# Routing in two phases beside the dense stage, and a last dense step that multiplies tile by tile

## The chip, the cores and the metric

One core of a Trainium2 chip runs the kernel. The metric is the device time of one execution in microseconds (us). Five engines work side by side, each on its own queue of instructions, and wait for each other by semaphores: TensorE (PE in the rows; PEld is its weight load), VectorE (DVE), ScalarE (ACT), GpSimd (POOL) and SyncE (SP), which only issues transfers.

## The reference

Attention with a hash mask (2 x 768 tokens, 8 heads of 64) feeds a dense two-layer block and then a routed block of 8 experts. What comes behind the attention is what matters here:

```python
h = x @ w_in                                  # x 1536 x 512, w_in 512 x 2048
g = h * np.clip(h + 3.0, 0.0, 6.0) / 6.0
x1 = g @ w_out                                # 1536 x 512
logits = x1 @ w_gate + np.log1p(np.exp(x1 @ w_noise)) * noise    # 1536 x 8
top2 = np.argpartition(-logits, 2, axis=1)[:, :2]
top2_w = softmax of the two chosen logits
for e in range(8):                            # each token goes through its two experts
    for k in range(2):
        mask = top2[:, k] == e
        out[mask] += top2_w[mask, k, None] * (np.maximum(x1[mask] @ w1[e], 0) @ w2[e])
```

## The kernel before

All float32 products are made of rounded parts: each operand is split into a high and a low part, and a product is high x high, high x low and low x high, so three matmuls. The 1536 tokens are 12 tiles of 128.

**Attention** fills the first part (lines 735 to 774, 892 to 908, 1143 to 1180, 1498 to 1522), a loop over pairs of heads. While it runs, SyncE fills the table `x_sorted` in DRAM with empty rows (`fill`, line 483).

**Dense stage** (`over_moe1`, line 368): three groups of four tiles, each group with 16 steps over slices of 128 of the 2048 hidden features, 48 steps in all. In every group steps 0 to 5 and 14, 15 are written out and the others are a hardware loop over pairs. A step of TensorE is `up(n + 1)`, 12 matmuls of 512 columns, then `down(n)`, 12 more: for each of the four tiles (banks 0 to 3) the two products with the high part of g, then, behind a wait for `g_low`, the four with its low part (lines 1200 to 1216). ScalarE in a step rounds the next wi and wo (`high_wi`, `high_wo`), makes relu of the up product and rounds g (`relu`, `high_g`). VectorE in a step makes the low part of wi (`low_wi(n + 2)`), of wo (`low_wo(n + 1)`), then `hard_swish(n + 1)` and `low_g(n + 1)`; anything more in the step stands behind these on its queue (line 1569). SyncE loads wi and wo two steps ahead (line 576). GpSimd has nothing to do in this stage.

At the start of a group ScalarE and VectorE save the four tiles of the group before to `x1_all` (`save_x1`, two tiles each), and in steps 2 to 5 TensorE turns one tile each (`x1_transpose`), multiplies it with the gate weights (`gate`), and VectorE copies the 16 logits (`copy_gate`). So the logits of the first eight tiles exist after step 5 of the last group. The last group's four tiles have no next group: behind the last `down` all four are saved, turned (`last_transpose`, line 1250) and multiplied (`last_gate`).

**Routing** follows, for all 12 tiles at once (lines 1597 to 1690), 96 columns for 12 tiles x 8 experts: log1p(exp) with the help of ScalarE (lines 990 to 995), the two largest of each token (`max`, `max_index`), masks of the lower and the higher chosen expert, weights, and slots. A token's slot in expert e is 400 e plus its rank among the tokens of e. The ranks come from TensorE (lines 1279 to 1286) as products of masks with a triangle and with ones, in banks 0 and 1. Tokens past 400 of an expert go to overflow tiles, up to OVT, that each engine runs at the end if there are any. Nearly every instruction of the chain is a `link`: the next waits until it is written.

GpSimd then writes the rows of each tile to `x_sorted` by an indirect DMA, 12 for the lower expert, and, behind the load of expert 0's rows, 12 for the higher one (lines 779 to 789). SyncE waits for all twelve low writes, loads the rows of expert 0 (`load_rows`, line 564), and later those of each next expert.

**Expert stage** (lines 1341 to 1374): expert by expert, rows turned, up, relu, down, turned back, scaled, and added to the output rows by gather and scatter of GpSimd.

Of the kernel before, what the change touches and what calls it, by code (L numbers as in the profile page):

```python
# [13 lines left out]
P = 128  # L14
# [7 lines left out]
def build(nc, q_in, k_in, v_in, proj, w_in, w_out, w_gates, noise, w1, w2, out):  # L22
    PAIRS, _, S = q_in.shape
    B, D, NBITS = noise.shape[1], P // 2, 6
# [21 lines left out]
    OVT = 18  # L46
# [15 lines left out]
    with ctx:  # L62
# [20 lines left out]
        noise_sb = sb("noise_sb", [P, B, SC, NE])  # L83
# [25 lines left out]
        blocks, incl, first_f, base_f = (sb(f"b{i}", [P, NE]) for i in range(4))  # L109
        delta = sb("delta", [P, NE])  # L110
        past = g_sp
# [145 lines left out]
        gate_copied = sem("gate_copied")  # L257
        last_x1T_ready = sem("last_x1T_ready")
# [125 lines left out]
        def tile_of(group, j):  # L384

            return (j // 2) * SC + 2 * group + j % 2
# [244 lines left out]
        def _(pool):  # L631
# [11 lines left out]
            nc.gpsimd.iota(jump_i, pattern=[[-CAP, NE]], base=OV0 - CAP, channel_multiplier=0)  # L643
            nc.gpsimd.iota(token_i, pattern=[[S, B], [1, SC]], base=0, channel_multiplier=SC)
            nc.gpsimd.iota(step_i, pattern=[[P, NT]], base=CAP, channel_multiplier=0).then_inc(ident_ready, 1)
# [130 lines left out]
            pool.wait_ge(zero_filled, 16 * 2 * BODIES)  # L776
            pool.wait_ge(x1_act, NT // 2)
            pool.wait_ge(x1_dve, NT // 2)
            pool.wait_ge(slots_ready, 1)
            for t in range(NT):  # L780
                nc.gpsimd.indirect_dma_start(  # L781
                    out=x_sorted, out_offset=bass.IndirectOffsetOnAxis(ap=sl_lo[:, t:t + 1], axis=0),
                    in_=x1_all[:, t, :], in_offset=None, bounds_check=SLOTS - 1).then_inc(low_scattered, 16)
            pool.wait_ge(slots_ready, 2)
            pool.wait_ge(xs_loaded, 32)
            for t in range(NT):
                nc.gpsimd.indirect_dma_start(
                    out=x_sorted, out_offset=bass.IndirectOffsetOnAxis(ap=sl_hi[:, t:t + 1], axis=0),
                    in_=x1_all[:, t, :], in_offset=None, bounds_check=SLOTS - 1).then_inc(high_scattered, 16)
# [43 lines left out]
        def _(act):  # L833
# [23 lines left out]
            def load_small():  # L857
                act.dma_start(wg_sb, w_gates).then_inc(small_loaded, 16)
                act.dma_start(noise_sb, noise).then_inc(small_loaded, 16)
# [82 lines left out]
            def save_x1(group):  # L942

                act.wait_ge(down_ready, (group + 1) * FCH)
                for j in range(GT // 2):
                    nc.scalar.activation(x1_all[:, tile_of(group, j), 0:DM], banks[:, j, :], ACT.Copy,
                                         scale=1.0 / 6.0).then_inc(x1_act, 1)

            def copy_x1T(n):
# [3 lines left out]
                nc.scalar.copy(x1T, banks[:, 4, :]).then_inc(x1T_copied, 1)  # L953

# [12 lines left out]
            def moe1_step(n, f, group, i):  # L967
# [11 lines left out]
                if (group, f) in FIRST_SPLITS:  # L979
                    high_piece(FIRST_SPLITS[group, f])  # L980

# [8 lines left out]
            act.wait_ge(gate_abs, 1)  # L990
            nc.scalar.activation(g_e, g_az, ACT.Exp, scale=-1.0).then_inc(gate_exp, 1)
            act.wait_ge(gate_u, 1)
            nc.scalar.activation(g_l, g_u, ACT.Ln).then_inc(gate_ln, 1)
            act.wait_ge(top_dif, 1)
            nc.scalar.activation(ex, dif, ACT.Exp).then_inc(top_exp, 1)
# [54 lines left out]
        def _(pe):  # L1050
# [149 lines left out]
            def down(n, i, f):  # L1200
# [3 lines left out]
                first, last = f == 0, f == FCH - 1  # L1204
                if first and isinstance(n, int) and n == 0:
# [28 lines left out]

            pe.wait_ge(small_loaded, 32)
# [11 lines left out]

            over_moe1(pe, moe1_step)

            def last_transpose(n):  # L1250
                j, bank, _ = LAST_TILES[n]
# [5 lines left out]

            def last_gate(n):
# [5 lines left out]
            pe.wait_ge(x1T_copied, (GROUPS - 1) * GT)  # L1264
            pe.wait_ge(gate_copied, (GROUPS - 1) * GT)
            for n in range(3):
                last_transpose(n)
# [11 lines left out]
            pe.wait_ge(masks_ready, 1)  # L1279
            pe.wait_ge(ident_ready, 4)  # L1280
            mm(banks[:, 0, 0:NT * NE], upper, m_both.rearrange("p t e -> p (t e)"), start=True, stop=False)
            for t in range(NT - 1):
                later = NT - 1 - t
                mm(banks[:, 0, (t + 1) * NE:NT * NE].rearrange("p (t e) -> p t e", e=NE), ones_bf,
                   m_both[:, t:t + 1, :].to_broadcast([P, later, NE]), start=False, stop=t == NT - 2)
            products(banks[:, 1, 0:NE], [(ones_bf, m_both[:, t, :]) for t in range(NT)]).then_inc(ranks_ready, 1)
# [117 lines left out]
        def _(dve):  # L1404
# [145 lines left out]
            def save_x1(group):  # L1550

                dve.wait_ge(down_ready, (group + 1) * FCH)
                for j in range(GT // 2, GT):
                    nc.vector.tensor_scalar(x1_all[:, tile_of(group, j), 0:DM], banks[:, j, :], 1.0 / 6.0, None,
                                            ALU.mult).then_inc(x1_dve, 1)

            def copy_gate(n):
                dve.wait_ge(gate_ready, n + 1)
                nc.vector.tensor_copy(glog[:, tile_of(*divmod(n, GT)), :], banks[:, 5, 0:2 * NE]) \
                    .then_inc(gate_copied, 1)  # L1560

# [7 lines left out]
            def moe1_step(n, f, group, i):  # L1569
# [10 lines left out]
                if (group, f) in FIRST_SPLITS:  # L1580
                    low_piece(FIRST_SPLITS[group, f])

# [7 lines left out]
            for b in range(B):  # L1590
# [6 lines left out]
            dve.wait_ge(gate_copied, NT)  # L1597
            lg, z = glog[:, :, 0:NE], glog[:, :, NE:2 * NE]
            nc.vector.scalar_tensor_tensor(out=g_az[:, :, :], in0=z, scalar=-1.0, in1=z, op0=ALU.mult,
                                           op1=ALU.max).then_inc(gate_abs, 1)  # L1600
            dve.wait_ge(ident_ready, 4)
            nc.vector.tensor_copy(iota_f[:, :], iota_i[:, :])
            nc.vector.tensor_copy(base_f[:, :], base_i[:, :])
            nc.vector.tensor_copy(jump_f[:, :], jump_i[:, :])
            nc.vector.tensor_copy(x1_all[:, :, TOKEN], token_i[:, :])
            link(nc.vector.tensor_copy(step_f[:, :], step_i[:, :]))
            dve.wait_ge(gate_exp, 1)
            nc.vector.tensor_scalar(g_u[:, :, :], g_e[:, :, :], 1.0, None, ALU.add).then_inc(gate_u, 1)
            dve.wait_ge(gate_u, 1)
            link(nc.vector.scalar_tensor_tensor(out=g_c[:, :, :], in0=g_u[:, :, :], scalar=1.0, in1=g_e[:, :, :],  # L1610
                                                op0=ALU.subtract, op1=ALU.subtract))
            link(nc.vector.reciprocal(g_ru[:, :, :], g_u[:, :, :]))
            link(nc.vector.tensor_tensor(g_c[:, :, :], g_c[:, :, :], g_ru[:, :, :], ALU.mult))
            dve.wait_ge(gate_ln, 1)
# [244 lines left out]
```

## Time and profile before

| | before |
|---|---|
| three runs | 896.16 to 898.74 us, median 897.55 |
| the profiled execution | 896.07 us, its span 894.2 us |
| TensorE busy | 824.1 us, 92% |
| VectorE busy | 523.0 us, 58% |
| ScalarE busy | 433.1 us, 48% |
| GpSimd busy | 287.3 us, 32% |

Times in the rows are in us from the start of the span. The page cuts the span into 40 slices of 22.4 us; a digit is tenths, 9 being 90% or more, and PEclk is the clock granted to TensorE in tenths of 2.4 GHz. The attention ends near 263 us, the dense stage at 524.65, and the expert stage starts near 569.

### The profile page before, as it was taken

How to read it: one execution, taken by the hardware profiler on the slowest of the kernel's cores; microseconds unless marked ns; L12 is line 12 of the kernel's file. 1: busy time of each engine (PE TensorE's matmuls, PEld its weight loads, DVE VectorE, ACT ScalarE, POOL GpSimd, SP SyncE). 2: the span in 40 equal slices, each digit the busy share in tenths (PEclk: the TensorE clock that was granted, in tenths of full speed). 3: DMA queues.
4: the chain of work that ended last, by engine and by line, in shares of the span. 5: the costliest groups of instructions: out<-in, count | busy, mean ns of one | idle time of the engine just before them, and what ended most of it. 6: DMA issues, size and time to landing. Idle time of an engine off the chain costs nothing.

```text
span 894.2 us, 13786 instructions
## 1 busy us (share of the span) xinstructions
PE 824.1 (92%) x4600; PEld 760.8 (85%) x4600; DVE 523.0 (58%) x1021; ACT 433.1 (48%) x824; POOL 287.3 (32%) x369
## 2 busy tenths in 40 slices
PE   3999999999999999999999970499999999999994
PEld 2999999999978888888888860499999999999983
DVE  3999998999955447445634453246455554645520
ACT  1888888798855446444534430233343243333310
POOL 3788778886520000000000004412221413224131
PEclk7999999999999999999999995699999999999998
DMA  7797779776154344223222203674564746546020
GB/s 206 182 239 221 210 194 262 211 216 178 53 190 165 99 131 153 87 94 94 95 77 88 82 0 119 240 233 149 173 191 132 221 152 195 165 136 198 23 80 27
DMA packets 60104, 133.34 MB, mean 149 GB/s; under 512 B 9464, under 2 KB 12792, under 8 KB 60048
## 3 DMA queue, kind: packets, MB, share of 16 engines
q1 hardware_dynamic: 51552, 112.94, 42.9%
q0 software_dynamic: 7680, 18.18, 6.1%
q10 hardware_dynamic: 816, 1.50, 0.7%
q8 instruction: 32, 0.52, 0.3%
q14 instruction: 24, 0.20, 0.1%
HBM read 80.87 MB, written 27.40 MB: 121 GB/s over the span
## 4 chain that ended last, share of the span: by engine, by line
PE 90%; DMA 2%; DVE 2%; issue 1%; POOL 1%; ACTq 1%; ACT 1%; SPq 0%; POOLq 0%; DVEq 0%
PE banks L1056 80%; PE banks L1104 7%; PE banks L1310 1%; PE banks L1297 1%; POOL x_sorted L781 1%; ACTq L848 1%; DMA xs<-x_sorted 1%; DMA k_lm<-bits 0%; DMA wi_raw<-in_moe_w_in_dram 0%; DMA k_raw<-in_k_dram 0%; PE banks L1224 0%; DVE probs L1470 0%; DMA x_sorted<-x_all,sl_lo 0%; DVE pT_l L1415 0%; PE banks L1254 0%
## 5 line engine op out<-in xcount | busy, mean ns | idle before, releaser
L1056 PE MATMUL banks<-xT_h,experts 128*128 128x400 f32 x512 | 143.9, 346 | 1.2 <-DVE xT_l L1415 1.2
L1056 PE MATMUL banks<-hT_h,experts 128*128 128x400 f32 x448 | 120.1, 349 | 0.0
L781 POOL DMA_INDIRECT x_sorted<-x_all,sl_lo x12 | 12.0, 1004 | 289.0 <-DVE sl_hi L1680 285.6
L1470 DVE TENSOR_SCALAR_CACHE_REDUCE probs<-banks 128x768 f32<-128x768 f32 x96 | 91.9, 958 | 22.1 <-PE banks L1056 18.8
L800 POOL DMA_INDIRECT out_dram<-y_sb,put_at x32 | 41.4, 1293 | 187.1 <-DVE y_sb L1745 147.7
L877 ACT CAST pT_h<-banks 128x384 fp32r<-128x384 f32 x192 | 82.9, 485 | 35.3 <-PE banks L1104 35.0
L1007 ACT ACTIVATE hT_h<-banks 128x400 fp32r<-128x400 f32 x56 | 28.3, 505 | 147.8 <-PE banks L1056 147.8
L1415 DVE SCALAR_TENSOR_TENSOR pT_l<-banks,pT_h 128x384 fp32r<-128x384 f32 x192 | 97.1, 547 | 4.1 <-ACT pT_h L877 3.7
L868 ACT ACTIVATE probs<-probs,neg_max 128x768 f32<-128x768 f32 x96 | 91.2, 950 | 17.0 <-DVE probs L1470 15.4
L1056 PEld LDWEIGHTS banks<-xT_h,experts 128*128 128x128 f32 x512 | 96.0, 190 | 1.6 <-DVE xT_l L1415 1.5
L1702 DVE SCALAR_TENSOR_TENSOR hT_l<-banks,hT_h 128x400 fp32r<-128x400 f32 x56 | 32.2, 574 | 102.0 <-ACT hT_h L1007 102.0
L1056 PE MATMUL banks<-xT_l,experts 128*128 128x400 f32 x256 | 88.8, 347 | 0.0
L1548 DVE TENSOR_TENSOR experts<-stage_all,experts 128x1024 fp32r<-128x1024 f32 x64 | 78.3, 1223 | 17.8 <-ACT experts L940 17.8
L1535 DVE SCALAR_TENSOR_TENSOR g_f<-g_f,banks 128x512 f32<-128x512 f32 x48 | 33.0, 688 | 89.0 <-ACT g_f L927 89.0
L1056 PEld LDWEIGHTS banks<-hT_h,experts 128*128 128x128 f32 x448 | 81.2, 188 | 0.0
L1104 PE MATMUL banks<-ident,probs 128*128 128x128 f32 x576 | 79.9, 275 | 1.2 <-DVE pT_l L1415 1.0
L1056 PE MATMUL banks<-hT_l,experts 128*128 128x400 f32 x224 | 77.3, 345 | 0.0
L1056 PE MATMUL banks<-x0T_h,wi_h 128*128 128x512 f32 x192 | 75.5, 393 | 1.6 <-POOL x0T_l L727 1.6
L1056 PE MATMUL banks<-wo_h,g_h 128*128 128x512 f32 x192 | 75.4, 393 | 0.0
L1056 PE MATMUL banks<-wo_l,g_h 128*128 128x512 f32 x192 | 74.8, 389 | 0.0
L1056 PE MATMUL banks<-x0T_h,wi_l 128*128 128x512 f32 x192 | 74.8, 389 | 0.0
L1056 PE MATMUL banks<-x0T_l,wi_h 128*128 128x512 f32 x192 | 74.7, 389 | 0.0
(207 smaller groups left out, 1807.6 us busy)
## 6 DMA issues: line engine op xcount, KB each, us to landing
stage_all<-in_moe_w_dram SPq DMA_DIRECT2D x64, 512.0 KB, 3.9
wi_raw<-in_moe_w_in_dram SPq DMA_DIRECT2D x48, 256.0 KB, 2.9
wo_raw<-in_moe_w_out_dram SPq DMA_DIRECT2D x48, 256.0 KB, 2.7
x_sorted<-empty_row SPq DMA_DIRECT2D x7, 1548.0 KB, 6.7
xs<-x_sorted SPq DMA_DIRECT2D x16, 403.1 KB
k_hh<-k_pair_h SPq DMA_DIRECT2D x28, 192.0 KB
q_raw<-in_q_dram SPq DMA_DIRECT2D x8, 384.0 KB, 4.9
k_raw<-in_k_dram SPq DMA_DIRECT2D x8, 384.0 KB, 5.6
```

Source lines behind the costliest of these rows:

```text
L781: nc.gpsimd.indirect_dma_start(out=x_sorted, out_offset=bass.IndirectOffsetOnAxis(ap=sl_lo[:, t:t + 1], axis=0), in_=x1_all[:, t, :], in_o ...
L800: return nc.gpsimd.indirect_dma_start(out=out, out_offset=bass.IndirectOffsetOnAxis(ap=at, axis=0), in_=src, in_offset=None, bounds_check= ...
L868: nc.scalar.activation(probs[i], probs[i], ACT.Exp, bias=neg_max[:, at], scale=-1.0, accum_out=den[b][:, at]).then_inc(probs_ready, 1)
L877: nc.scalar.copy(pT_h[b][:, half * HC:(half + 1) * HC, u * P:(u + 1) * P], banks[:, TURNED + half, 0:HALF].rearrange("p (c q) -> p c q", c ...
L1007: nc.scalar.activation(hidden(n)[0], banks[:, n % 2, 0:CAP], ACT.Relu).then_inc(h_high, 1)
L1056: ins = mm(o, lhsT, rhs, start=first and n == 0, stop=last and n == len(pairs) - 1)
L1104: last = nc.tensor.transpose(banks[:, TURNED + half, i * P:(i + 1) * P], probs[g % 3][:, k0:k0 + P], ident)
L1415: return nc.vector.scalar_tensor_tensor(out=low, in0=x, scalar=scale, in1=high.bitcast(FP32), op0=ALU.mult, op1=ALU.subtract)
L1470: nc.vector.tensor_scalar(probs[i].rearrange("p (h n) -> p h n", h=2), banks[:, g % 2 * 2:g % 2 * 2 + 2, 0:HALF], MASKED, None, ALU.min, A ...
L1535: nc.vector.scalar_tensor_tensor(out=g_f[i % 2], in0=g_f[i % 2], scalar=6.0, in1=banks[:, 7 - i % 2, :], op0=ALU.min, op1=ALU.mult) \
L1548: nc.vector.tensor_tensor(low, piece[k % 4], high.bitcast(FP32), ALU.subtract).then_inc(piece_low, 1)
L1702: nc.vector.scalar_tensor_tensor(out=low, in0=banks[:, n % 2, 0:CAP], scalar=0.0, in1=high.bitcast(FP32), op0=ALU.max, op1=ALU.subtract) \
```

## The change

The three tile groups get an order by group (`tile_of`), so the first eight tiles are one range; the noise is laid out to fit. The routing is cut into functions that take a phase: phase 0 is tiles 0 to 7, phase 1 tiles 8 to 11. Phase 0 runs in steps 5 to 12 of the last dense group: one function behind each step's own work on VectorE, Exp and Ln on ScalarE in steps 6, 7 and 9, the ranks on TensorE behind step 10, in banks 4 and 5. For that the last group is written out in full instead of looping. Phase 1 runs after the dense stage as all did before. Between the phases the counts, the room left of the 400 and the overflow blocks are carried on. GpSimd writes the low and the high rows of phase 0 first, then the low ones of phase 1, and behind the load of expert 0's rows the high ones of phase 1. In the last `down` each tile gets its three products in a row and is announced by itself (`last_down`), and the transposes of two tiles stand between the others' products. OVT goes from 18 to 20.

```diff
-    OVT = 18
+    OVT = 20
...
             for group in range(GROUPS):
+                if group == GROUPS - 1:
+                    for f in range(FCH):
+                        step(group * FCH + f, f, group, f)
+                    break
                 for f in range(6):
                     step(group * FCH + f, f, group, f)
...
-            return (j // 2) * SC + 2 * group + j % 2
+            return group * GT + j
...
+        EARLY = (GROUPS - 1) * GT
+        PHASES = (slice(0, EARLY), slice(EARLY, NT))
...
+            pool.wait_ge(x1_act, EARLY // 2)
+            pool.wait_ge(x1_dve, EARLY // 2)
+            pool.wait_ge(slots_ready, 2)
+            for t in range(EARLY):
+                scatter_rows(t, sl_lo, low_scattered)
+            for t in range(EARLY):
+                scatter_rows(t, sl_hi, high_scattered)
             pool.wait_ge(x1_act, NT // 2)
             pool.wait_ge(x1_dve, NT // 2)
...
+            pool.wait_ge(slots_ready, 3)
+            for t in range(EARLY, NT):
+                scatter_rows(t, sl_lo, low_scattered)
+            pool.wait_ge(slots_ready, 4)
             pool.wait_ge(xs_loaded, 32)
...
+            for t in range(EARLY, NT):
+                scatter_rows(t, sl_hi, high_scattered)
...
                 for j in range(GT // 2):
+                    if group == GROUPS - 1:
+                        act.wait_ge(last_down, 2 * j + 1)
...
+                if group == GROUPS - 1:
+                    if f == 6:
+                        decay(0)
+                    if f == 7:
+                        soft_log(0)
+                    if f == 9:
+                        top_ratio(0)
...
+                if isinstance(n, int) and n == STEPS1 - 1:
+                    pe.wait_ge(g_low, n + 1)
+                    for at, (j, _, _) in enumerate(LAST_TILES):
+                        gh, gl = (g[i][:, j * P:(j + 1) * P] for g in (g_h, g_l2))
+                        products(banks[:, j, :], ((gh, wo_h[i]), (gh, wo_l[i]), (gl, wo_h[i])), False, True) \
+                            .then_inc(last_down, 1)
+                        if at >= 2:
+                            last_transpose(at - 2)
+                    return
...
+            def rank(phase, ranks, totals):
...
+                if group == GROUPS - 1 and f == 10:
+                    pe.wait_ge(x1T_copied, EARLY)
+                    pe.wait_ge(gate_copied, EARLY)
+                    rank(0, 4, 5)
...
-            for n in range(3):
-                last_transpose(n)
+            last_transpose(2)
...
+            rank(1, 0, 1)
...
+                link(nc.vector.tensor_tensor(excess[:, :], counts[:, :], room[:, :], ALU.subtract))
...
+                link(nc.vector.tensor_tensor(delta[:, :], delta[:, :], room[:, :], ALU.subtract))
+                link(nc.vector.tensor_tensor(delta[:, :], delta[:, :], base_f[:, :], ALU.subtract))
...
+                link(nc.vector.tensor_tensor(past[:, ts, :], rank_of, each(room, n), ALU.is_ge))
+                link(nc.vector.tensor_tensor(past[:, ts, :], past[:, ts, :], each(delta, n), ALU.mult))
...
+                if group == GROUPS - 1:
+                    if f == 5:
+                        tables()
+                        magnitude(0)
+                    if f == 6:
+                        log_terms(0)
+                    if f == 7:
+                        noisy_gates(0)
+                    if f == 8:
+                        top_two(0)
+                    if f == 9:
+                        choice_masks(0)
+                    if f == 10:
+                        weights(0)
+                    if f == 11:
+                        slots(0, 4, 5)
+                    if f == 12:
+                        overflow_table(0)
```

The functions `tables`, `magnitude`, `log_terms`, `noisy_gates`, `top_two`, `choice_masks`, `weights`, `slots` and `overflow_table` hold the instructions of lines 1597 to 1690, each on the tiles of its phase (`ts`). `tables` holds the conversions of lines 1602 to 1606 and runs once. `slots` has the added lines shown; the table of overflow tiles of phase 0 is kept and added to that of phase 1.

## Rows read from the trace of the kernel before

**Rows 1.** The page, part 2: TensorE's granted clock in 40 slices.
```profile
PEclk7999999999999999999999995699999999999998
```
**Rows 2.** List of waits, TensorE, 500 to 700 us: total, times, longest.
```profile
PE banks L1297 <- DMA xs<-x_sorted: 28.9, 1, 28.9
PE banks L1281 <- DVE m_both L1640: 7.9, 1, 7.9
```
**Rows 3.** Chain of waits, 480 to 580 us: start, length, what.
```profile
479.98 44.67 PE banks L1056 x197
...
524.67 0.60 ACT x_all L946
...
525.41 1.96 PE banks L1254 x16
527.37 3.56 PE banks L1056 x32
...
534.81 0.92 DVE top_v L1624 x12
...
535.76 1.73 DVE top_i L1627 x13
...
559.07 2.99 DMA x_sorted<-x_all,sl_lo
...
562.45 6.28 DMA xs<-x_sorted
```
**Rows 4.** Timeline of VectorE in the routing: start, length, line, operation, tiles.
```profile
531.35 0.26 DVE L1599 SCALAR_TENSOR_TENSOR g<-glog 128x96 f32<-128x96 f32 x1
...
532.02 0.21 DVE L1608 TENSOR_SCALAR g<-g 128x96 f32<-128x96 f32 x1
...
532.56 0.75 DVE L1612 RECIPROCAL g<-g 128x96 f32<-128x96 f32 x1
533.35 0.26 DVE L1613 TENSOR_TENSOR g<-g 128x96 f32<-128x96 f32 x1
533.64 0.26 DVE L1615 TENSOR_TENSOR g<-g 128x96 f32<-128x96 f32 x1
...
539.21 0.17 DVE L1646 TENSOR_TENSOR t<-t 128x12 f32<-128x12 f32 x1
539.41 0.17 DVE L1647 TENSOR_TENSOR t<-t 128x12 f32<-128x12 f32 x1
...
543.39 0.17 DVE L1679 CAST sl_lo<-sl_lo_f 128x12 uint32<-128x12 f32 x1
```
**Rows 5.** Timeline of ScalarE, 531 to 534 us.
```profile
531.94 1.28 ACT L993 ACT_TABLE_LOAD   x1
533.23 0.28 ACT L993 ACTIVATE g<-g 128x96 f32<-128x96 f32 x1
```
**Rows 6.** Timeline of GpSimd: first and fourth low write, longest gather of expert stage.
```profile
544.65 1.23 POOL L781 DMA_INDIRECT x_sorted<-x_all,sl_lo  x1 [285.63 <-DVE sl_hi L1680]
...
548.77 0.98 POOL L781 DMA_INDIRECT x_sorted<-x_all,sl_lo  x1 [0.31 <-issue]
...
708.77 2.13 POOL L795 DMA_INDIRECT prev<-out_dram,put_at  x1 [0.30 <-issue]
```
**Rows 7.** Timeline of VectorE in the dense stage's last steps.
```profile
505.01 0.69 DVE L1415 SCALAR_TENSOR_TENSOR g_l<-g_f,g_h 128x512 fp32r<-128x512 f32 x1 [0.69 <-ACT g_h L933]
505.62 0.68 DVE L1415 SCALAR_TENSOR_TENSOR wi_l<-wi_raw,wi_h 128x512 fp32r<-128x512 f32 x1
...
509.07 0.69 DVE L1535 SCALAR_TENSOR_TENSOR g_f<-g_f,banks 128x512 f32<-128x512 f32 x1 [2.04 <-ACT g_f L927]
...
521.33 0.69 DVE L1415 SCALAR_TENSOR_TENSOR g_l<-g_f,g_h 128x512 fp32r<-128x512 f32 x1 [0.69 <-ACT g_h L933]
```
**Rows 8.** Timeline of TensorE: first matmul of the last down, and ranks.
```profile
521.75 0.39 PE L1056 MATMUL banks<-wo_h,g_h 128*128 128x512 f32 x1
...
538.86 0.66 PE L1284 MATMUL banks<-m_both,ones_bf 128*128 128x88 bf16 x11
```

More of the change, by code:

```diff
@@ L108, in build @@
         counts = sb("counts", [P, NE])
-        blocks, incl, first_f, base_f = (sb(f"b{i}", [P, NE]) for i in range(4))
+        blocks, incl, first_f, base_f, excess, held, room, start_f = (sb(f"b{i}", [P, NE]) for i in range(8))
         delta = sb("delta", [P, NE])
+        te_part = sb("te_part", [P, OVT])
         past = g_sp
@@ L987, in _ @@
                 nc.scalar.copy(buffer, banks[:, bank, :]).then_inc(last_x1T_act, 1)
[L990 to L995, printed above, removed]
+            decay(1)
+            soft_log(1)
+            top_ratio(1)
             def x_high(e, c):
@@ L1233, in gate @@
                     .then_inc(gate_ready, 1)
+            def rank(phase, ranks, totals):
+                ts = PHASES[phase]
+                first, n = ts.start, ts.stop - ts.start
+                pe.wait_ge(masks_ready, phase + 1)
+                pe.wait_ge(ident_ready, 4)
+                mm(banks[:, ranks, 0:n * NE], upper, m_both[:, ts, :].rearrange("p t e -> p (t e)"), start=True, stop=False)
+                for t in range(n - 1):
+                    later = n - 1 - t
+                    mm(banks[:, ranks, (t + 1) * NE:n * NE].rearrange("p (t e) -> p t e", e=NE), ones_bf,
+                       m_both[:, first + t:first + t + 1, :].to_broadcast([P, later, NE]), start=False, stop=t == n - 2)
+                products(banks[:, totals, 0:NE], [(ones_bf, m_both[:, first + t, :]) for t in range(n)]) \
+                    .then_inc(ranks_ready, 1)
             pe.wait_ge(small_loaded, 32)
@@ L1276, in _ @@
             last_gate(3)
[L1279 to L1286, printed above, removed]
+            rank(1, 0, 1)
             def x_transpose(e, c):
@@ new lines, in top_two @@
+            def top_two(phase):
+                ts = PHASES[phase]
+                for t in range(ts.start, ts.stop):
+                    last = nc.vector.max(top_v[:, t, :], noisy[:, t, :])
+                link(last)
+                for t in range(ts.start, ts.stop):
+                    last = nc.vector.max_index(top_i[:, t, :], top_v[:, t, :], noisy[:, t, :])
+                nc.vector.tensor_tensor(dif[:, ts], top_v[:, ts, 1], top_v[:, ts, 0], ALU.subtract).then_inc(top_dif, 1)
+                link(last)
+                link(nc.vector.tensor_copy(top_f[:, ts, :], top_i[:, ts, 0:2]))
@@ L1581, in moe1_step @@
                     low_piece(FIRST_SPLITS[group, f])
+                if group == GROUPS - 1:
+                    if f == 5:
[15 more added lines that the diff above has]
+                        overflow_table(0)
             over_moe1(dve, moe1_step)
@@ L1594, in _ @@
                     .then_inc(gate_copied, 2)
[L1597 to L1611, printed above, removed]
@@ L1690, in _ @@
-            nc.vector.tensor_scalar(tile_expert[:, :], te_f[:, :], -1.0, None, ALU.add).then_inc(tables_ready, 1)
+            magnitude(1)
+            log_terms(1)
+            noisy_gates(1)
+            top_two(1)
+            choice_masks(1)
+            weights(1)
+            slots(1, 0, 1)
+            overflow_table(1)
             def x_low(e, c):
```

234 lines of the change are left out of this document (142 added, 92 removed).

## The prediction

> **What bounds the kernel now.** I read the page's 40 slices first. The granted clock stays at the 2.4 GHz level except around one hole in the middle, where it drops to the 1.2 GHz level [rows 1]. The list of TensorE's waits says what the hole is: 28.9 us waiting for the rows of expert 0 and 7.9 us waiting for the masks of the routing; the rest is small [rows 2]. The chain of waits gives the order [rows 3]. The dense stage runs without a gap up to 524.65 (197 matmuls in 44.67 us, 0.227 us each). Then come the saves, 16 transposes, the gates (they end at 530.93), about 12.5 us of short chained VectorE instructions, twelve indirect writes by GpSimd, 3.0 us until the last has landed, and a row load of 6.3 us. On both sides of the hole TensorE is the bound. So work inside the hole costs its full length, and work moved beside the dense stage costs nothing as long as the engine that takes it has room and TensorE is fed in time.
>
> **1. Twelve scatters become four.** GpSimd's timeline shows the first low write at 544.65 and the fourth at 548.77 [rows 6]; the twelfth starts at 559.07 [rows 3]. From the fourth to the twelfth is 10.30 us, eight times 1.29. Landing counts from the last start: 2.99 us now, and I keep that; bounds 2.5 and 3.5, since fewer transfers are in flight. **Minus 10.3 us.** The twelve high writes come after the row load and no wait of TensorE names them [rows 2], so having four there is worth nothing.
>
> **2. The chain of VectorE works on 4 tiles instead of 12.** From its timeline [rows 4]: a chained instruction on 96 columns repeats after 0.29 us (533.35 to 533.64), one on 12 columns after 0.20 us (539.21 to 539.41). In a line, that makes 0.22 for 32 columns and 0.255 for 64. The reciprocal on 96 takes 0.79 (532.56 to 533.35); with the same fixed part I estimate 0.40 on 32.
> - Magnitude, Exp, 1+e: 0.67 now (531.35 to 532.02). The table conversions between them leave, and what stays is 0.20 + 0.04 + 0.22 + 0.03 = 0.49. Minus 0.2.
> - To the first use of Ln: 1.62 now. VectorE's own part shrinks to 0.20 + 0.22 + 0.40 + 0.22 = 1.04. ScalarE must load a table for Ln: 1.28 us from 531.94, Ln itself from 533.23 [rows 5]. That was just hidden (Ln ends 0.13 before it is used) and now ends last: 0.02 + 1.28 + 0.01 + 0.22 = 1.53 after Exp ends, against the 1.72 of now. Minus 0.2: half a microsecond of the shorter chain is lost to a new wait.
> - Four more chained steps, 0.07 each: minus 0.3.
> - Maxima 0.92 for twelve, 1.73 for their indices [rows 3]; a third of it stays. Minus 1.7.
> - Masks and weights: minus 0.3. The ranks, now 1 + 3 + 4 matmuls instead of 24, stay hidden behind the weights.
> - Slots: five instructions more (excess, two on delta, the comparison split in two; plus 1.0 us), the rest shorter (minus 0.65). Plus 0.36.
>
> Sum **minus 2.3 us**; bounds minus 1.5 (if every instruction kept 0.27) and minus 2.8. The second table load, for the last Exp, begins when Ln ends and takes 1.28 us, while VectorE needs 1.9 us to the difference: hidden.
>
> A rule that speaks against this: after Ln's table load the row shows the activation 0.01 us behind it [rows 5]. The Trainium skill (ScalarE: Activation LUTs, What ACT_TABLE_LOAD costs) puts a drain of 1.38 us beside each load. Here, with no cover left, that would take 1.4 us off the gain.
>
> **3. Last step tile by tile.** The last 12 down matmuls start at 521.75 [rows 8]. The last low part of g is written from 521.33 for 0.69 us, to 522.02 [rows 7]. Before, the matmuls on it came 1.8 us later; now the third matmul of the first tile needs it and the wait stands ahead of all, so TensorE stands still for 0.3 us. From 522.06: 12 x 0.227 = 2.7 and 16 transposes of 0.11 (1.96 us for 16 as the chain has them, 1.8 to the gates' start) = 1.8, the saves and copies lying beside them except for 0.1 at the fourth tile. Gates start at 526.7 instead of 527.2 (3.56 before 530.93) [rows 3]. **Minus 0.5 us**, bounds 0 and minus 1: little, because the transposes are on TensorE all the same and only the 0.6 us save and the later ones go under matmuls.
>
> **4. Ranks of the first eight tiles, in the dense stage.** 1 + 7 + 8 = 16 small matmuls behind step 10. Eleven of the same kind took 0.66 us [rows 8] at the lower clock level [rows 1], 0.06 each. Sixteen: 1.0 at that rate, 0.5 at the upper level. **Plus 0.5 us**, bounds 0.3 and 1.0. Its masks are made at the end of step 9, 4.5 us earlier, so it doesn't wait.
>
> **5. The early half, beside the dense stage.** A step is 24 matmuls, 5.44 us. VectorE has four instructions of 0.69 in it [rows 7], so 2.7 us are free. I added up the blocks with the steps above on 64 columns: 0.9, 1.3, 1.9 (with 0.85 waiting for Ln's table), 2.1, 0.9, 1.6, 3.9, 1.7, in all 14.3 us in eight steps. Only slots(0), 3.9 us, exceeds the free time. It comes behind the low part of g that ends at 505.70. Queued behind it on VectorE is the low part of wi, which starts at 505.62 now [rows 7] and would end at 505.70 + 3.85 + 0.69 = 510.2. TensorE wants it at 524.65 - 2.72 - 2 x 5.44 = 511.05. Slack 0.8 us, so nothing; 0.2 us more in each of its 20 instructions would cost TensorE about 3 us, and I keep up to 1 us in the range. Next after it is hard_swish: its 509.07 [rows 7] becomes 510.9, g_high follows 1.4 later at 512.3, needed at 513.8. ScalarE's table loads (1.28) fit into the wait for the up product, which for VectorE is 2.04 us ahead of hard_swish [rows 7] and for ScalarE, one instruction earlier, about as long. Unrolling takes nothing from TensorE, whose looped steps have no gap [rows 3]. SyncE's queue keeps its order. OVT 20 fills two more tiles of zeros in the attention stage and adds no overflow pass, since the same tokens choose the same experts: nothing.
>
> GpSimd is idle in the dense stage. Its slots are ready at about 509.6, so sixteen scatters of 1.29 run from 510.7 to 531.3. A scatter beside VectorE's two-input work can be longer: in the expert stage one gather took 2.13 us [rows 6]. The late slots are written at 543.39 - 2.3 = 541.1; the early scatters have 30 us, 1.9 us each. The loads of wi and wo beside them are issued two steps ahead of their use (lines 576 to 584), so a landing later by some us is hidden.
>
> **Sum**: -10.3 - 2.3 - 0.5 + 0.5 = -12.6; I take **-12.5 us**. The profiled run has a span of 894.2 and took 896.07, with 1.9 outside. It becomes 883.6, span 881.7. The median of the runs before is 1.5 above it, so against the median I forecast 897.55 - 12.5 = **885.05 us**.
>
> **The rivals.**
> - *The early scatters drag.* For: the 2.13 row. Sixteen of 2.13 + 0.30 end at 549.6; four late ones start there, 3.9 to the last, 3.0 to land: 556.5 instead of 562.05. Gain 5.5: 892.0. Against: that row is the longest of the whole expert stage; writes with VectorE quiet take 0.98 [rows 6], and all sixteen would have to be that long. A page knows this as a rule: the Trainium skill (SBUF — State Buffer, SBUF: two separate sides) has GpSimd shut out of a shared port pair while VectorE holds it, with 3.1 us for a small transfer. An estimate with that page's figure: 16 x 3.1 from 510.7 is 560.3, and the rows then come 5 us later than now, 902.7.
> - *A drain behind the table load* in the late chain: 1.4 us less gain, 886.5. The row speaks against it.
> - *No room in the dense pipeline* (slower): the routing doesn't run beside it but pushes TensorE by its full length, since each block stands ahead of the low part of the next wi. 14.3 us of VectorE plus two loads and three activations of ScalarE, 3.4 us: 885.05 + 17.7 = 902.7. It decides once more than 12.5 of these 17.7 us reach TensorE. Against: 2.7 us free in each step, and 5 us from the low part of wi to its use.
> - *The early slots aren't early* (slower): GpSimd does the sixteen first in any case. Were they to start with the late slots at 541.1, the last late low would start at 566 instead of 559.1: 904. They hurt only if they start after about 534; for now they are due at 510.
> - *The end of the hole isn't GpSimd's issue* but the moving of the data, which is the same in all: within 0.3% of now. Against: the idle time between two writes is 0.30 us, put down to issue and not to a transfer [rows 6], and the landing behind the twelfth is only 3 us.
>
> **How the numbers follow.** Chances: forecast 0.84, drag 0.05, drain 0.02, no room 0.04, not early 0.02, data-bound 0.03. Bounds of the forecast: best -10.8 - 2.8 - 1.0 + 0.3 = -14.3, 883.3; worst -9.8 - 1.5 + 1.0 + 1.0 = -9.3, 888.3. Medians scatter by 1.3 us to either side (896.16 to 898.74), so I widen it to 882.0 to 889.5. It leaves out drag and the slower rivals. About 0.3% (2.7 us) is what a measurement of this kernel can tell from no change. Faster by more: 0.84 + 0.05 + 0.02 = 0.91; within: 0.03; slower: 0.06.
>
> **What would show each step right or wrong.** Step 1: four scatters between the last slot and the row load, 1.29 apart. Step 2: from the gates' end to the slots' write 10.2 us instead of 12.5, with VectorE waiting some 0.5 for Ln. Step 3: a wait of about 0.3 for the low part of g in front of the last down. Step 4: 16 short matmuls within 0.9 us at the upper clock. Step 5: no wait of TensorE for VectorE in the last group; sixteen scatters ended before 541. A wait for wi in steps 12 and 13, or GpSimd still in its early scatters when the late slots are written, would make the prediction wrong.

## The result, and the profile after

The changed kernel takes 887.39 us in the median of four runs (884.78 to 888.51), against 897.51 before: ratio 0.9883, 95% interval 0.9858 to 0.9909. That is 10.1 us, where 12.5 were forecast (885.05). The profiled execution took 887.32 us, its span is 885.3, against 896.07 and 894.2: 8.8 us less. Two rows of the page, part 1 and the granted clock of part 2, which answers to [rows 1]:

```profile
PE 826.5 (93%) x4600; PEld 762.0 (86%) x4600; DVE 532.3 (60%) x1083; ACT 436.1 (49%) x829; POOL 285.8 (32%) x369
...
PEclk9999999999999999999999996699999999999997
```

The hole in the clock is still there. TensorE's waits of 263 to 700 us, which answer to [rows 2]:

```profile
PE banks L1358 <- DMA xs<-x_sorted: 18.9, 1, 18.9
PE banks L1290 <- DVE m_both L1690: 5.6, 1, 5.6
...
PE banks L1096 <- DVE g_l L1476: 0.3, 1, 0.3
```

The first two lost 10.0 and 2.3 us; the third is the new wait of step 3. No wait for VectorE stands in the steps that carry the early routing (steps 5 to 12). The chain of waits from the early ranks (L1293) to the landed rows, which answers to [rows 3]:

```profile
503.36 0.16 PE banks L1293 x7
...
525.89 2.32 PE banks L1096 x9
...
530.84 3.56 PE banks L1096 x32
...
535.31 1.28 ACT L984
...
536.61 0.24 ACT g L984
...
537.84 0.38 DVE top_v L1674 x4
...
538.25 0.65 DVE top_i L1677 x5
...
549.70 2.80 DMA x_sorted<-x_all,sl_lo
...
552.89 6.29 DMA xs<-x_sorted
```

The second row is the last down, the third the gates. The table load for Ln (L984) now is a link of the chain; before it was beside it. GpSimd's timeline, which answers to [rows 6] (in the first row below the early low writes begin, the third is the last early high one, then the first late one):

```profile
514.34 1.23 POOL L788 DMA_INDIRECT x_sorted<-x_all,sl_lo  x1 [252.31 <-issue]
515.87 1.42 POOL L788 DMA_INDIRECT x_sorted<-x_all,sl_lo  x1 [0.30 <-issue]
...
534.81 0.98 POOL L788 DMA_INDIRECT x_sorted<-x_all,sl_hi  x1 [0.30 <-issue]
545.85 0.98 POOL L788 DMA_INDIRECT x_sorted<-x_all,sl_lo  x1 [10.06 <-DVE sl_hi L1736]
```

Sixteen early writes end at 535.8, ten microseconds before the first late one.

From the gates' end to the landed rows of expert 0 the kernel before took 568.74 - 530.93 = 37.81 us, the changed one 559.18 - 534.40 = 24.78: **13.0 us less**, a little more than forecast. But the gates end 3.47 us later than before, and the expert stage is 0.66 us longer. So the question is not what the routing brought, but what stands ahead of it.

**Where the 3.5 us are.** Most of them arise before the dense stage has done a step. The chain of waits at the end of the attention, before:

```profile
245.83 4.01 DMA wi_raw<-in_moe_w_in_dram
...
250.99 1.08 POOL x0T_l L727
...
252.21 9.81 PE banks L1056 x42
```

and after:

```profile
246.03 5.36 DMA wi_raw<-in_moe_w_in_dram
...
252.51 1.10 POOL x0T_l L737
...
253.75 8.44 PE banks L1096 x29
```

The first load of wi is issued 0.2 us later and then takes 1.35 us longer to land; ScalarE, whose next copy in its queue waits for it, stands ahead of GpSimd's `low_x0`, and that ahead of TensorE. TensorE starts 1.54 us later. Then it runs slower. A row of the table by stretches (length, busy of PE, PEld, DVE, ACT, POOL, granted clock, share of DMA, GB/s) for 254 to 256 us, before:

```profile
254.00:256.00 2.00, 2.00 (x11) 1.64 (x10) 0.17 (x2) 0.69 (x1) 0.00 (x0) 1.00 0.43 103
```

and after:

```profile
254.00:256.00 2.00, 2.00 (x7) 1.54 (x7) 1.22 (x3) 0.28 (x1) 0.00 (x0) 0.62 0.10 24
```

Seven matmuls instead of eleven in 2 us: the clock is at its lower level, 1.2 GHz, for most of them. The first down product starts at 260.89 instead of 257.77, 3.12 us later, 1.54 by the start and 1.58 by the clock. What SyncE issues shortly ahead of that load is the last fill of `x_sorted`. The list of DMA issues from 225 to 256 us, before:

```profile
x_sorted<-empty_row SPq DMA_DIRECT2D x1, 258.0 KB, 2.6
```

and after:

```profile
x_sorted<-empty_row SPq DMA_DIRECT2D x1, 774.0 KB, 4.3
```

SyncE fills the table in eight transfers of six tiles of 128 rows. With OVT 18 it has 43 tiles, and the eighth transfer has one; with OVT 20 it has 45, and the eighth has three. It is issued at the end of the last pair of heads; the fill of the output (384 KB in both kernels) follows it, and the wi load is next in the queue. The longer load begins with a longer issue. SyncE's timeline, before:

```profile
245.83 0.55 SPq L551 DMA_DIRECT2D wi_raw<-in_moe_w_in_dram  x1
```

and after:

```profile
246.03 1.28 SPq L560 DMA_DIRECT2D wi_raw<-in_moe_w_in_dram  x1
```

So 0.73 of the 1.35 us lie in the issuing instruction.

### The profile page after: what moved, and what is told of

Same layout as the page of the kernel before. It is cut to its first block, busy times and chain, and to the rows that moved or that the text cites. A ratio compares the mean times of both kernels' runs of the same rounds, so it can differ in the third digit from the quotient of the medians.

```text
span 885.3 us, 13750 instructions
## 1 busy us (share of the span) xinstructions
PE 826.5 (93%) x4600; PEld 762.0 (86%) x4600; DVE 532.3 (60%) x1083; ACT 436.1 (49%) x829; POOL 285.8 (32%) x369
## 4 chain that ended last, share of the span: by engine, by line
PE 90%; DMA 3%; DVE 2%; issue 1%; ACTq 1%; ACT 1%; POOL 0%; SPq 0%; POOLq 0%; DVEq 0%
PE banks L1096 80%; PE banks L1144 7%; PE banks L1371 1%; PE banks L1358 1%; ACTq L866 1%; DMA xs<-x_sorted 1%; DMA k_lm<-bits 1%; DMA wi_raw<-in_moe_w_in_dram 1%; DMA out_dram<-y_sb,put_at 0%; DMA k_raw<-in_k_dram 0%; PE banks L1273 0%; DMA x_sorted<-x_all,sl_lo 0%; POOL x_sorted L788 0%; DVE probs L1531 0%; PE banks L1323 0%
```

## The experiments

Each kernel was timed beside the kernel before on the same chip; the medians of the latter were 897.38 (experiments 1 to 4), 897.11 (5 to 8) and 897.26 (9 to 11).

**1. OVT 18 in the changed kernel.**

```diff
-    OVT = 20
+    OVT = 18
```

> The changed kernel with OVT 18 instead of 20, nothing else. Theory (the last fill of x_sorted): it writes 258 KB instead of 774 KB right ahead of the first load of wi, so that load lands in about 4.0 us as before and not in 5.36; TensorE then starts the dense stage before its clock has fallen. First down product at about 257.8 instead of 260.9, total 3.1 us less, near 884.3. Rival (the late start of the dense stage is a matter of the one execution): no difference, 887.4, and the load lands in 5 us or more again.

Measured 884.44 us (884.22 to 885.38), ratio 0.9861 (0.9846 to 0.9876). The chain of waits and the DMA issues of its trace:

```profile
246.44 4.12 DMA wi_raw<-in_moe_w_in_dram
```

```profile
x_sorted<-empty_row SPq DMA_DIRECT2D x1, 258.0 KB, 2.9
```

The load lands in 4.1 us again, and TensorE's clock is full throughout the start of the dense stage. The median is 2.95 us below the changed kernel's first one.

**2. OVT 20 in the kernel before.**

```diff
-    OVT = 18
+    OVT = 20
```

> The kernel before with OVT 20 instead of 18, nothing else. Theory (the last fill): wi lands 1.3 us later and the clock falls ahead of the dense stage, so 1.3 to 3.1 us slower than before, 898.9 to 900.6. Rival (matter of the one execution, or of the two-phase routing): no difference, 897.5.

Measured 899.89 us (nine runs, 897.45 to 901.88), ratio 1.0031 (1.0018 to 1.0044), 2.5 us slower. In its chain of waits:

```profile
244.92 5.33 DMA wi_raw<-in_moe_w_in_dram
```

So the 1.3 us of the load belong to the two tiles of the table and have nothing to do with the routing in two phases. In this trace, that of the fastest of the nine runs, the clock did not fall, though TensorE waited 2.9 us for GpSimd as in the changed kernel.

**3. The last fill at the start of the last pair of heads**, OVT 20.

```diff
+                    if not onward:
+                        fill(m, r)
                     if onward:
                         sp.wait_ge(v_split, pair)
...
                     moves(10)
-                    fill(m, r)
+                    if onward:
+                        fill(m, r)
```

> The changed kernel (OVT 20) with the last fill of x_sorted and of the output issued at the start of the last pair of heads instead of its end, some 28 us earlier. Theory (the fills share the DMA engines with the first wi and wo loads): wi lands in about 3 us (its median elsewhere is 2.9), 2.3 us sooner than now, and the clock stays at its upper level, so 4 us less, near 883.5, a little below the kernel with OVT 18. Rival (it is the size of the table of overflow tiles and not the transfer): still 887.4. Second rival (the fills now collide with moves of the attention): attention longer by the same 1 to 2 us, no net gain.

Measured 884.75 us (883.06 to 885.59), ratio 0.9855 (0.984 to 0.9871). The size of the table is as in the changed kernel and 2.6 us are gone: it is the transfer and its place, not the table. The fill of the output moved with it, so this run alone does not say which of the two mattered; experiment 1 does, where only the fill of the table is smaller. The wi load is off the chain, which now comes to the dense stage by way of the attention's own last steps (the diagonals, the moves of o). But the full 4 us did not come, and in its profiled execution the clock fell although TensorE waited only 1.9 us:

```profile
254.00:256.00 2.00, 2.00 (x6) 1.58 (x5) 0.00 (x0) 0.00 (x0) 0.51 (x1) 0.50 0.68 180
```

**4. The last dense step as before**, all else as in the changed kernel.

```diff
-                    pe.wait_ge(g_low, n + 1)
-                    for at, (j, _, _) in enumerate(LAST_TILES):
-                        gh, gl = (g[i][:, j * P:(j + 1) * P] for g in (g_h, g_l2))
-                        products(banks[:, j, :], ((gh, wo_h[i]), (gh, wo_l[i]), (gl, wo_h[i])), False, True) \
-                            .then_inc(last_down, 1)
-                        if at >= 2:
-                            last_transpose(at - 2)
+                    for j in range(GT):
+                        gh = g_h[i][:, j * P:(j + 1) * P]
+                        products(banks[:, j, :], ((gh, wo_h[i]), (gh, wo_l[i])), False, False)
+                    pe.wait_ge(g_low, n + 1)
+                    for j in range(GT):
+                        ins = products(banks[:, j, :], ((g_l2[i][:, j * P:(j + 1) * P], wo_h[i]),), False, True)
+                    ins.then_inc(last_down, 4)
                     return
...
-            last_transpose(2)
+            for n in range(3):
+                last_transpose(n)
```

> The changed kernel with the last dense step as before: all products with the high part of g, then those with the low part, then the saves and all transposes. Theory (the tile by tile order is worth little since the transposes cost TensorE the same): 0.3 us slower than the changed kernel, and the wait for the low part of g, 0.26 us, is gone; from the last down's first product to the gates 5.4 to 5.5 us instead of 4.8. Rival (tile by tile is a real part of the gain): 1 us or more slower. Second rival (the moved wait costs more than the order gives): faster.

Measured 886.73 us (884.73 to 888.45), no difference that the runs can show. The trace can, between two points of TensorE that nothing else touches: the last ranks of the early tiles and the start of the gates. In this kernel's chain of waits

```profile
501.94 0.16 PE banks L1293 x7
...
529.68 3.56 PE banks L1096 x32
```

these are 27.74 us apart, in the changed kernel 530.84 - 503.36 = 27.48. The order tile by tile is worth **0.26 us**, its wait included. Five more traces with that order (changed kernel again, experiments 1, 3, 5 and 10) have 27.44 to 27.48, so the 0.26 is clear of the scatter.

**5. All writes of rows late**, the routing itself in two phases.

```diff
-            pool.wait_ge(slots_ready, 2)
-            for t in range(EARLY):
-                scatter_rows(t, sl_lo, low_scattered)
-            for t in range(EARLY):
-                scatter_rows(t, sl_hi, high_scattered)
...
-            for t in range(EARLY, NT):
+            for t in range(NT):
                 scatter_rows(t, sl_lo, low_scattered)
...
-            for t in range(EARLY, NT):
+            for t in range(NT):
                 scatter_rows(t, sl_hi, high_scattered)
```

> The changed kernel with both phases of the routing as they are, but GpSimd writes all twelve low tiles only behind the late slots, and all twelve high ones behind the load of expert 0's rows, as the kernel before. Theory (the gain of step 1 is GpSimd's own issue time): the last low write starts 8 x 1.29 = 10.3 us later, so 10.3 us slower than the changed kernel, 897.7. Rival (the end of the hole is the moving of the data, or the early writes were no help): less than 5 us slower.

Measured 895.69 us (ten runs, 894.61 to 897.86), where 897.7 was expected: 8.3 above the changed kernel's first median and 9.9 above its second, below. GpSimd's timeline:

```profile
544.18 1.23 POOL L788 DMA_INDIRECT x_sorted<-x_all,sl_lo  x1 [283.25 <-issue]
...
558.60 0.98 POOL L788 DMA_INDIRECT x_sorted<-x_all,sl_lo  x1 [0.30 <-issue]
```

From first to last 14.42 us, in the changed kernel 3.85: 10.6 us. From the gates' end (532.53) to the landed rows (567.82) 35.3 us, 10.5 more than the changed kernel and 2.5 less than the kernel before. So the part of the gain that is GpSimd's is 10.5 us, and the shorter chain alone is worth 2.5. The two profiled executions differ by only 7.9 us, because this one reached the gates 1.9 us earlier (its clock stayed up after a wait of 2.8 us) and ran expert 0 0.7 us faster; both move from run to run, as below. That the medians differ by 8.3 for the same reasons is likely, but the traces show one execution each.

**6. The early writes held back until the last dense step.**

```diff
             pool.wait_ge(slots_ready, 2)
+            pool.wait_ge(last_down, 1)
             for t in range(EARLY):
```

> The changed kernel, in which GpSimd's sixteen early writes wait for the first tile of the last dense step (526.8 us in the changed kernel's trace instead of 513.1). Theory (slack of GpSimd between 536 and 545.8): the sixteen run from 527.9 to 548.5, the first late write starts at 548.6 instead of 545.85, so 2.8 us slower, 890.2. Rival (the early writes can be anywhere before the late slots, or GpSimd is slowed by the short VectorE instructions of the late chain): 0, or over 5 us.

The profiled execution took 889.68 us, 2.4 more than the changed kernel's, and from the gates' end to the landed rows 27.70 us, 2.9 more. The median of the four runs, 887.36 (886.89 to 889.68) where 890.2 was expected, shows none of it: it equals the first median of the changed kernel and is 1.5 above its second. The mechanism stands by the trace. Its price in the total is open between 0 and 2.4 us, as the runs scatter by as much. The sixteen writes started at 527.32, the seventeenth at 548.16:

```profile
527.32 1.23 POOL L788 DMA_INDIRECT x_sorted<-x_all,sl_lo  x1 [265.86 <-PE banks L1097]
...
548.16 0.98 POOL L788 DMA_INDIRECT x_sorted<-x_all,sl_lo  x1 [0.30 <-issue]
```

**7. Three microseconds more on VectorE behind the early slots.**

```diff
                     if f == 11:
                         slots(0, 4, 5)
+                        for _ in range(15):
+                            link(nc.vector.tensor_copy(excess[:, :], blocks[:, :]))
```

> The changed kernel with 15 more chained copies of 8 columns, 0.20 us each and 3.0 in all, behind slots of phase 0 on VectorE in step 11; their result is not used. Theory (the step has 0.9 us of slack to the next up product): wi's low part ends at 516.85 instead of 513.85, TensorE stands still 2.1 us for it, total 889.5. Rival (the dense pipeline has no room and every block is paid): 3.0 us or more. Rival (there is more room than I read): nothing.

Measured 889.54 us (887.99 to 890.24), 2.15 more than the changed kernel's first median. TensorE's waits from 500 to 530 us have the row that is missing in the changed kernel:

```profile
PE banks L1096 <- DVE wi_l L1476: 2.4, 1, 2.4
```

The copies took 3.24 us on VectorE, not 3.0, and 2.4 of them reach TensorE: the step had 0.8 us of room (3.24 - 2.40). The mechanism of "no room" is real; it begins 0.8 us beyond this change. And it costs more than the wait. From the early ranks to the gates, in the chain of waits,

```profile
502.58 0.16 PE banks L1293 x7
...
534.35 3.56 PE banks L1096 x32
```

are 31.77 us instead of 27.48, so 4.3 more: 2.4 of waiting, and 1.9 because the granted clock fell after it (0.57 of full speed over 516 to 520 us, 1.00 in the changed kernel). The expectation had no such term. That the total met the 889.5 expected is luck: against the changed kernel's profiled execution this one (890.24) got back 0.8 us ahead of the ranks and 0.4 in the first expert, and the median lies lower still.

**8. The three repairs together**: OVT 18, the fill of experiment 3, and two tiles' high products ahead of the wait for g's low part.

```diff
-                    pe.wait_ge(g_low, n + 1)
+                    for j, _, _ in LAST_TILES[0:2]:
+                        gh = g_h[i][:, j * P:(j + 1) * P]
+                        products(banks[:, j, :], ((gh, wo_h[i]), (gh, wo_l[i])), False, False)
+                    pe.wait_ge(g_low, n + 1)
                     for at, (j, _, _) in enumerate(LAST_TILES):
                         gh, gl = (g[i][:, j * P:(j + 1) * P] for g in (g_h, g_l2))
-                        products(banks[:, j, :], ((gh, wo_h[i]), (gh, wo_l[i]), (gl, wo_h[i])), False, True) \
-                            .then_inc(last_down, 1)
+                        high = ((gh, wo_h[i]), (gh, wo_l[i])) if at >= 2 else ()
+                        products(banks[:, j, :], (*high, (gl, wo_h[i])), False, True).then_inc(last_down, 1)
```

> OVT 18, the last fill at the start of the last pair of heads, and in the last dense step the products with the high part of g of the first two tiles ahead of the wait for g's low part. Theory: the fill gives 3.0 us against the changed kernel as the kernel with OVT 18 did, the wait of 0.26 us is gone; where the clock stays up ahead of the dense stage another 0.5. 883.5 to 884.2. Rival (clock down at the dense stage's start whatever the fill does): 884.5 or more.

Measured 885.32 us (884.54 to 885.68), ratio 0.9858 (0.9837 to 0.9879), where 883.5 to 884.2 was expected: not better than OVT 18 alone. With the wi load out of the way TensorE still waits 2.0 us for GpSimd, behind the attention's own last steps, against 1.7 in experiment 1. Expert 0's first 168 matmuls took 33.69 us in its profiled execution, the longest of all traces here (32.16 to 33.69), 1.4 more than in experiment 1. That covers the difference for this one execution; why the median of the runs is no better stays open.

**9 to 11. The changed kernel, OVT 18, and OVT 18 with the mixed last step, side by side on one chip.**

> The changed kernel itself, timed beside the next two on one chip. Expected 887.4, with the load of wi landing in over 5 us.

> The changed kernel with OVT 18. Theory (the last fill costs 1.3 us by its transfer and up to 1.8 more where the clock falls in the longer wait): 1.3 to 3.1 us faster than the changed kernel beside it, 884.4 to 886.1. Rival (the 3 us between the earlier sets of runs was chance): within 0.5 us of it.

> OVT 18 and, in the last dense step, the products with the high part of g of the first two tiles ahead of the wait for g's low part; the last fill stays at the end of the last pair. Theory: 0.3 us faster than OVT 18 alone. TensorE's wait of 0.26 us for the low part is gone from the trace. Rival (the moved fill was what kept the combined version from gaining): no more than 0.3 to tell apart here, so only the trace can say.

The changed kernel took 885.84 us this time (884.10 to 886.82), ratio 0.9866 (0.985 to 0.9883). OVT 18 took 884.59 (884.00 to 885.49), the mixed one 884.11 (883.97 to 885.46), both 0.9859. Taking the two sets of each together, eight runs of the changed kernel have their middle at 886.5 (884.10 to 888.51), eight of OVT 18 at 884.4 (884.00 to 885.49): **2.1 us** between them. Side by side here it was only 1.25, just under the 1.3 to 3.1 expected, and the ranges overlap; it was 2.95 between the earlier sets. The best version is that of experiment 11, 13.2 us below the kernel before beside it; that it beats OVT 18 alone is not shown by 0.5 us of medians. The trace shows it. It has no wait for g's low part left, and from the early ranks to the gates

```profile
501.08 0.16 PE banks L1296 x7
...
528.05 3.56 PE banks L1096 x32
```

are 26.97 us, in experiment 8 as well, against 27.44 to 27.48 with all products tile by tile. So the mixed order is worth another 0.5 us, more than the wait of 0.26 that the list names.

All traces together tell the two parts of the fill's price apart: the later load and the fallen clock. With the fill of 774 KB ahead of it (seven traces: the changed kernel twice, experiments 2 and 4 to 7) ScalarE waited 3.2 to 3.4 us for wi; with 258 KB (four: the kernel before, 1, 10 and 11) it waited 2.0 to 2.2. That part is in every trace and is 1.2 us. The issue of the wi load on SyncE took 1.26 to 1.28 us in all seven, 0.55 or 0.56 in the four, and 0.53 in the two with the early fill (experiments 3 and 8), so 0.7 of the 1.2 us lie there. Whether the rest is the engines that the transfers share, or their order in the queue, no run separates. The clock fell in five of the seven and in none of the four, and once in the two with the early fill.

## Why the prediction was right, and where it was off

**Step 1, right.** Minus 10.3 was forecast, and first to last write shrank by 10.57 (14.42 to 3.85): eight times 1.29 and 0.25 more, because the first write of a series takes 1.23 instead of 0.98, and that one is now an early one. Landing went from 2.99 to 2.80. Experiment 5 gives the 10.5 us back.

**Step 2, right, to 0.2 us.** From the gates' end to the slots' write: 12.46 before, 534.40 to 544.79 = 10.39 after, minus 2.07 where 2.3 was forecast. The added wait for Ln came as described: ScalarE's table load ends at 536.59, Ln starts at 536.61, VectorE goes on at 536.94. VectorE stood still for 0.30 us of it, where some 0.5 was expected (0.59 in experiment 5); an instruction ahead of it was 0.29 us longer, see the last section. That row also decides the rival of a drain behind the load: here there is none, Ln starts 0.02 us behind it. By the rule of the Trainium skill (ScalarE: Activation LUTs, What ACT_TABLE_LOAD costs) Ln would have started at about 537.97, an estimate with that page's 1.38 us.

**Step 3, right in its mechanism, half its size.** The first product of the last down starts 0.46 us late (525.89 - 521.75, less 3.12 and 0.56 from ahead of it), of which 0.3 is listed as the wait for g's low part; the gates start 4.95 us behind it (530.84) instead of 5.62. That is a gain of 0.2, by experiment 4 of 0.26, where 0.5 stood. The forecast had the old start of the gates at 527.2, while its own row gives 530.93 - 3.56 = 527.37; with that it would have been 0.7. What was too small is TensorE's own part: 4.6 us were forecast from the end of the wait to the gates, and they took 4.95, and the wait cost 0.46 and not 0.3. The bounds of 0 and 1 hold it.

**Step 4, right.** The ranks stand at the end of the step that lies between these relu instructions of ScalarE, whose spacing is that of TensorE's steps:

```profile
500.64 0.69 ACT L945 ACTIVATE g_f<-banks,three 128x512 f32<-128x512 f32 x1 [0.82 <-PE banks L1096]
...
506.64 0.69 ACT L945 ACTIVATE g_f<-banks,three 128x512 f32<-128x512 f32 x1 [2.61 <-PE banks L1096]
...
512.08 0.69 ACT L945 ACTIVATE g_f<-banks,three 128x512 f32<-128x512 f32 x1 [2.04 <-PE banks L1096]
```

6.00 us with the ranks, 5.44 without: 0.56, forecast 0.5.

**Step 5, the routing beside the dense stage, right; its last sentence wrong.** The slots of the early tiles on VectorE in step 11:

```profile
508.74 0.69 DVE L1476 SCALAR_TENSOR_TENSOR g_l<-g_f,g_h 128x512 fp32r<-128x512 f32 x1 [0.69 <-ACT g_h L951]
509.35 0.16 DVE L1713 COPY counts<-banks 128x8 f32<-128x8 f32 x1
...
513.16 0.69 DVE L1476 SCALAR_TENSOR_TENSOR wi_l<-wi_raw,wi_h 128x512 fp32r<-128x512 f32 x1
```

3.81 us, forecast 3.85, and by experiment 7 a room of 0.8 us to the next up product, forecast 0.8. The price beyond the room was forecast as the wait alone; there the clock adds to it, 1.9 us behind a wait of 2.4. GpSimd's sixteen early writes ended long before the late slots; the rival of dragging writes stays at two of sixteen. But "OVT 20 fills two more tiles of zeros in the attention stage ... nothing" was the **failed term**. The prediction gave a reason why the overflow passes stay the same and none for the fill: neither its bytes nor its place in SyncE's queue had a price. The fill is cut by a rounding into eight transfers, both tiles fall into the last one, and behind that one and the fill of the output stands the first wi load, which TensorE's start of the dense stage hangs on. It costs 1.2 us in all traces that have it, and where the clock falls up to 1.6 more; 2.1 between the middles of eight runs each. That is most of the 2.4 us between the forecast 12.5 and the measured 10.1.

**The sum.** Forecast -12.5 against the profile's own time; the profiled execution has 3.12 (start of the dense stage), 0.35 (ranks less the gain of the last step, and rounding), -13.03 (the hole) and 0.66 (clock in the first expert), which is -8.9 in the span. The routing's own terms (ranks, last step, hole) come to -12.7, the forecast of them was -12.6. That they agree to 0.1 is in part luck: step 1 gave 0.5 more than forecast and the gap between the late slots and the first write 0.2, while steps 2, 3 and 4 together gave 0.6 less.

**The slower rivals** did not come. "No room" was tried by experiment 7 and is 0.8 us away. "Not early" was tried in part by experiment 6. That the hole's end were the moving of data falls by experiment 5.

## What to carry to other kernels

Look at what stands ahead of the first load of the next stage in the same queue: a constant that seems to change only a table's size can lengthen the one transfer that stands ahead of this load. A wait that lets TensorE stand still can cost more than its own length, as the clock may fall behind it. Where work is cut into equal pieces with a rest, ask which piece the rest falls into and what waits behind it. And where a chain of short instructions is shortened, look for what ran beside it (here a table load of 1.28 us that had been hidden by 0.13 us): that can be the next thing to end last.

## What the runs showed of the hardware that I had not expected

- **The clock after a short wait is not settled by the wait's length.** Before the dense stage TensorE waited 2.7 to 2.9 us in seven traces and ran on at the lower level for 3 to 4 us in five of them, at the full level in two; in the six others (1.5 to 2.0 us) it fell once, behind 1.9 us (experiment 3). In experiment 7 it fell inside the dense stage, behind a single wait of 2.4 us. The same level change at the start of the expert stage lets 168 matmuls take between 32.16 and 33.69 us. Together these two places can move a run by some 3 us (an estimate, 1.6 and 1.5), most of the 4.4 us between the fastest and the slowest of the changed kernel's eight runs. What decides is open; no run here tells.
- **A write of rows beside VectorE's work can be longer, and the same ones are each time.** Two of the sixteen early writes, the second and the fourth, took 1.42 and 1.45 us instead of 0.98. In all seven other traces with the early writes at this place and nothing added to VectorE's step (experiments 1, 3, 4, 8 to 11) it is the same two, 1.42 to 1.46 us long. In experiment 7, where VectorE's work is shifted against them, it is the third, ninth and twelfth (1.38, 1.48 and 1.23). In experiment 6, where the same sixteen run beside the end of the dense stage and the short late chain, it is none. Which of VectorE's instructions does it is open. The Trainium skill (SBUF — State Buffer, SBUF: two separate sides) lets GpSimd's writing of descriptors wait while VectorE holds a shared port. That is compatible with these rows, but the price here is some 0.45 us for each of two writes. With that page's example (3.1 us instead of 0.62) it would be an estimated 2.5 us for each.
- **The other way round too, and there the rows show until when.** VectorE's addition of 1 to e (32 columns) takes 0.18 us in experiment 5, with GpSimd idle (at 533.45). In the changed kernel it takes 0.47:

```profile
535.33 0.47 DVE L1653 TENSOR_SCALAR g<-g 128x32 f32<-128x32 f32 x1 [0.30 <-ACT g L979]
```

  GpSimd's last early write runs from 534.81 to 535.79, and the addition ends at 535.80. It starts 0.5 to 0.7 us into such a write in seven traces (the changed kernel twice, experiments 1, 3, 4, 6 and 10), is 0.28 or 0.47 us long, and ends within 0.01 us of the write in every one. Where it starts in the write's first 0.03 us (experiments 8 and 11), it takes 0.18 and 0.20 and is not held. It lay under the wait for Ln and cost nothing.
